# Router matmuls in four column tiles, another order of copies and weight pieces in the slot loop, and earlier loads of the last layer's rows

### What is the reference?

```python
# local/global attention: 4 batches, 8 heads, 512 local and 32 global positions, head width 64
s_g  = scale * q_g @ k_all^T                     # global rows see all 544 keys
out_g = softmax(s_g) @ v_all
s_l  = [scale * q_l @ k_g^T, where(|i - j| <= 32, scale * q_l @ k_l^T, -1e9)]
out_l = softmax(s_l) @ v_all
x = concat(out_g, out_l) as 2176 rows of 512

# mixture of 8 experts, 512 -> 1024 -> 512, one expert per row
logits = x @ w_gate
e_idx  = argmax(logits);  gate_w = softmax(logits)[e_idx]
eom    = sigmoid(x @ w_output_gate)
for e in range(8):
    out[e_idx == e] = gate_w * eom[:, e] * (relu(x[e_idx == e] @ w1[e]) @ w2[e])

# last layer, 512 -> 2048 -> 512
h = out @ w_in
g = where(h > 0, h, exp(min(h, 0)) - 1)
return g @ w_out
```

### What was edited?

The router copies its transposed blocks into a ring of six buffers. The four matmuls of a group write to four column tiles of the array, 32 output rows each, with gate weights padded by zeros to 32 columns, and a matmul with a fixed 0/1 matrix (`stack`, made by GpSimd) adds the four parts while it turns the logits back. VectorE instead of ScalarE copies the logits. The pieces of expert 1 split inside the router begin at unit 13 and are seven; before they began at unit 8 and were eight. In the slot loop ScalarE copies relu and the next slot's rows ahead of the second batch of pieces, and `hT` behind it in its own slot instead of at the head of the next; VectorE follows. The second half of the pieces is loaded and split in the order `SECOND`. The first three row tiles of the last layer are loaded by ScalarE's queue in the slot loop (three buffers), and chunk 0 waits for its weight pieces two at a time.

```diff
+    SECOND = [HALF + n // 2 + n % 2 * (HALF // 2) for n in range(HALF)]
...
+    XB = 6
+    xTr, _ = place(base + 2 * JW * 4 - XB * BANK * 4, "xT_route", [P, XB, BANK], F32)
+    qrow, qk_end = place(base + 2 * JW * 4 - 4 * BANK * 4, "q_rows", [P, 2, QT, 2, D], F32)
+    krow, qk_end = place(qk_end, "k_rows", [P, 2, QT, 2, D], F32)
+    assert qk_end == base + 2 * JW * 4
...
-    LT, at = place(hrow_at, "logitsT", [2 * E, 2, BANK], F32)
+    LT, at = place(hrow_at, "logitsT", [P, 2, BANK], F32)
...
-    wg, at = place(at, "w_gates", [P, KD, 2 * E], F32)
+    wg, at = place(at, "w_gates", [P, KD, 4 * E], F32)
+    stack, at = place(at, "sum_of_parts", [P, 2 * E], F32)
...
+        X2_FIRST = [5, 6, 0]
+        Y_EARLY = TT - 3
+        assert 4 + E <= Y_EARLY <= TT
...
-        U_SPLIT, EARLY = 8, HALF
+        assert 4 * E * KD == P
+        U_SPLIT, EARLY = 13, 7
...
-                for n in range(HALF):
-                    load_piece(e, HALF + n, w2[one, n * P:(n + 1) * P, :].rearrange("o p c -> (o p) c"))
+                for n, q in enumerate(SECOND):
+                    r = q - HALF
+                    load_piece(e, HALF + n, w2[one, r * P:(r + 1) * P, :].rearrange("o p c -> (o p) c"))
...
-            for t in range(4):
-                sp.wait_ge(s_yst, 16 * (YPAD + t + E))
-                load_y(t, t % 2, t, t < 2)
...
+            pool.wait_ge(s_rc, 10 + B)
+            nc.gpsimd.memset(stack[:, :], 0.0).then_inc(s_steps, 1)
+            pool.wait_ge(s_steps, 8)
+            for k in range(KD):
+                nc.gpsimd.affine_select(out=stack[:, :], in_=stack[:, :], compare_op=ALU.not_equal, fill=1.0,
+                                        base=-4 * E * k, pattern=[[-1, 2 * E]], channel_multiplier=1
+                                        ).then_inc(s_stack, 1)
+                pool.wait_ge(s_stack, k + 1)
...
+                if n == PIECES - XB:
+                    act.wait_ge(s_rL, GROUPS)
...
             def slot(s, first=False):
                 if not first:
-                    slot_hth(s - 1)
                     new, more = job_after(s - 1)
                     with act.If(new):
                         split_part(more, 1)
+                slot_relu(s)
+                slot_xth(s + 1)
+                if not first:
                     new, more = job_after(s)
                     with act.If(new):
                         split_part(more, 0)
-                slot_relu(s)
-                slot_xth(s + 1)
+                slot_hth(s)
...
-            with act.Fori(1, SLOTS) as s:
+            with act.Fori(1, Y_EARLY) as s:
+                slot(s)
+            act.wait_ge(s_yst, 16 * (YPAD + 2 + E))
+            for t, (row, arrived) in enumerate(((y2a, s_y2[0]), (y2b, s_y2[1]), (y2c, s_y2c))):
+                act.dma_start(row[:, :], y_sorted[t * P:(t + 1) * P, :]).then_inc(arrived, 16)
+            with act.Fori(Y_EARLY, SLOTS) as s:
                 with act.If(s <= last):
                     slot(s)
...
+            for n in range(3):
+                x2_hi(n, n, X2_FIRST[n])
...
+            def route_LT(c):
+                dve.wait_ge(s_rL, c + 1)
+                if c >= 2:
+                    dve.wait_ge(s_rB, c - 1)
+                w = unit_width(c)
+                dve.tensor_copy(LT[:, c % 2, 0:w], bank(RL_B[c % 2], w)).then_inc(s_LT, 1)
...
+                if k == 3 and c > 0:
+                    route_LT(c - 1)
...
             def slot(s, first=False):
                 if not first:
-                    slot_htl(s - 1)
                     new, more = job_after(s - 1)
                     with dve.If(new):
                         split_part(more, 1)
+                slot_xtl(s + 1)
+                if not first:
                     new, more = job_after(s)
                     with dve.If(new):
                         split_part(more, 0)
-                slot_xtl(s + 1)
-                if not first:
                     slot_y(s - 1)
+                    slot_htl(s)
 
             for n in range(EARLY, PIECES):
                 expert1_lo(n)
...
-            def route_L(u):
-                c, k = UNITS[u]
+            def route_L(c):
                 w = unit_width(c)
-                if u == KD:
+                if c == 1:
                     pe.wait_ge(s_max, LAST)
-                if k == 0 and c >= 2:
+                if c >= 2:
                     pe.wait_ge(s_LT, c - 1)
-                pe.wait_ge(s_rTc[u % 2], u // 2 + 1)
-                m = pe.matmul(bank(RL_B[c % 2])[0:2 * E, 0:w], wg[:, k, :], xTr[:, u % 2, 0:w],
-                              start=(k == 0), stop=(k == KD - 1))
-                if k == KD - 1:
-                    m.then_inc(s_rL, 1)
+                for z in range(2):
+                    pe.wait_ge(s_rTc[z], KD // 2 * (c + 1))
+                for k in range(KD):
+                    m = pe.matmul(bank(RL_B[c % 2])[4 * E * k:4 * E * (k + 1), 0:w], wg[:, k, :],
+                                  xTr[:, (c * KD + k) % XB, 0:w], start=True, stop=True)
+                m.then_inc(s_rL, 1)
 
             def route_back(c):
                 pe.wait_ge(s_LT, c + 1)
                 for t in range(unit_width(c) // P):
                     at = (4 * c + t) * 2 * E
-                    m = pe.transpose(bank(RB_B)[:, at:at + 2 * E], LT[:, c % 2, t * P:(t + 1) * P],
-                                     ident[0:2 * E, 0:2 * E])
+                    m = pe.matmul(bank(RB_B)[:, at:at + 2 * E], LT[:, c % 2, t * P:(t + 1) * P], stack[:, :],
+                                  start=True, stop=True)
                 m.then_inc(s_rB, 1)
 
             def unit(u):
 
                 c, k = UNITS[u]
-                route_L(u)
+                if k == 2 and c > 0:
+                    route_back(c - 1)
                 if u + 2 < len(UNITS):
                     route_T(u + 2)
-                if k == 2 and c > 0:
-                    route_back(c - 1)
+                if k == KD - 1:
+                    route_L(c)
 
 
             attn_P(DUOS - 1, 3)
             attn_O(DUOS - 1, 2)
             pe.wait_ge(s_wg, 32)
+            pe.wait_ge(s_wgz, 1)
+            pe.wait_ge(s_stack, KD)
             route_T(0)
...
+            def x2_rows_T(b, row):
                 for k in range(KD):
-                    a = pe.transpose(bank(X2_B[n % 2])[:, k * P:(k + 1) * P], y2row[n % 2][:, k * P:(k + 1) * P],
-                                     ident[:, :])
+                    a = pe.transpose(bank(b)[:, k * P:(k + 1) * P], row[:, k * P:(k + 1) * P], ident[:, :])
                 a.then_inc(s_T2, 1)
+
+            def x2_T(m, z):
+                pe.wait_ge(s_y2[z], m * 8 + z * 8)
+                pe.wait_ge(s_x2l, m - 1)
+                x2_rows_T(X2_B[z], y2row[z])
 
             sort(10, 11, OR_B, ohr2, rhs_o)
             pe.wait_ge(s_xtl, last + 2)
-            x2_T(0, 0, first=True)
-            x2_T(1, 1, first=True)
+            for n, (row, arrived) in enumerate(((y2a, s_y2[0]), (y2b, s_y2[1]), (y2c, s_y2c))):
+                pe.wait_ge(arrived, 16)
+                x2_rows_T(X2_FIRST[n], row)
             slot_Y(last)
-            x2_T(2, 2)
-            x2_T(3, 3)
-            pe.wait_ge(s_lo, E * PIECES + PIECES)
-            pe.wait_ge(s_y, last + 2)
-            pe.wait_ge(s_orow, 1)
...
-                pe.wait_ge(s_x2l, c * 4 + 4)
+                pe.wait_ge(s_x2l, c * 4 + 3)
                 for f in range(KF2):
+                    if isinstance(c, int) and c == 0 and f % (PC // P) == 0:
+                        pe.wait_ge(s_lo, E * PIECES + HALF + 2 * (f // (PC // P) + 1))
                     last_U(g + f, f, w, z)
                     if f >= F_X2 and f < F_X2 + 4:
-                        x2_T(c * 4 + (4 + f - F_X2), f - F_X2)
+                        n = f - F_X2
+                        x2_T(c * 4 + (3 + n), (n + 1) % 2)
                     if f >= 2:
                         if isinstance(c, int) and c == 0:
+                            if f == 2:
+                                pe.wait_ge(s_y, last + 2)
+                                pe.wait_ge(s_orow, 1)
                             pe.wait_ge(s_lo, (E + 1) * PIECES + (f - 2) + 1)
                         last_Z(g + (f - 2), f - 2, tiles, tile)
                 last_Z(g + (KF2 - 2), KF2 - 2, tiles, tile)
```

More of the change, by code:

```diff
@@ L77, in local_global_attention_moe_elu @@
     x2h1, _ = place(at, "x2T_hi1", [P, KD, BANK], F32R)
-    xTr, _ = place(at + 2 * PC * 4, "xT_route", [P, 2, BANK], F32)
     stage_a, at = place(at, "stage_a", [P, 4, PC], F32)
@@ L105, in local_global_attention_moe_elu @@
     at = base + JW * 4
-    qrow, at = place(at, "q_rows", [P, 2, QT, 2, D], F32)
-    krow, at = place(at, "k_rows", [P, 2, QT, 2, D], F32)
+    XB = 6
[3 more added lines that the diff above has]
+    assert qk_end == base + 2 * JW * 4
     vrow, at = place(at, "v_rows", [P, 2, 2, QT, D], F32)
@@ L114, in local_global_attention_moe_elu @@
     qT, at = place(at, "qT", [P, 2, SL], F32)
```

(89 more changed lines are left out.)

### What did one profiled run look like?

How to read it: one execution, slowest core, us unless ns; L and a number is a source line. 1 busy time by engine, 2 the same in 40 slices (tenths; PEclk the granted TensorE clock), 3 DMA queues, 4 the chain that set the end, 5 groups by cost and what they waited for, 6 DMA issues and landing times.

```text
span 885.6 us, 17113 instructions
## 1 busy us (share of the span) xinstructions
PE 811.2 (92%) x4926; PEld 656.6 (74%) x4927; DVE 433.3 (49%) x1136; ACT 409.8 (46%) x950; POOL 75.1 (8%) x149
## 2 busy tenths in 40 slices
PE   5888888983999999998997999999999999999995
PEld 3566656532788888886886889888899988888994
DVE  2565666548626266457426555334434434343441
ACT  5788788551216345355334454433343433333342
POOL 5000000000011111111110000100010010001001
PEclk9999999995999999999998999999999999999998
DMA  8677776753015276268417311000010100011000
GB/s 205 146 180 169 173 175 151 264 199 98 25 47 176 97 237 225 88 207 289 146 41 226 122 45 49 36 1 24 25 48 1 48 36 0 12 36 47 0 24 36
DMA packets 112479, 91.93 MB, mean 104 GB/s; under 512 B 79104, under 2 KB 83200, under 8 KB 112448
## 3 DMA queue, kind: packets, MB, share of 16 engines
q1 hardware_dynamic: 107408, 75.02, 29.9%
q0 software_dynamic: 5040, 16.52, 5.1%
HBM read 76.30 MB, written 15.20 MB: 103 GB/s over the span
## 4 chain that ended last, share of the span: by engine, by line
PE 76%; SPq 7%; ACT 5%; DVE 4%; DMA 3%; issue 3%; ACTq 1%; POOL 0%; DVEq 0%
PE ps L1414 21%; PE ps L1424 21%; PE ps L1347 12%; PE ps L1368 11%; PE ps L1357 2%; PE ps L1270 2%; SPq L370 2%; DMA stage_a<-in_moe_w 2%; ACT scores L620 1%; SPq L339 1%; PE ps L1393 1%; ACT weights_hi L630 1%; SPq L368 1%; PE ps L1258 1%; SPq L366 1%
## 5 line engine op out<-in xcount | busy, mean ns | idle before, releaser
L768 ACT ACTIVATE h_relu<-ps 128x384 f32<-128x384 f32 (+1 forms) x80 | 42.7, 534 | 165.0 <-DVE h_min L1109 165.0
L1414 PE MATMUL ps<-x2T_hi,weights_hi 128*128 128x384 f32 (+1 forms) x320 | 114.6, 358 | 1.8 <-DVE x2T_lo L1089 1.8
L1414 PE MATMUL ps<-x2T_lo,weights_hi 128*128 128x384 f32 (+1 forms) x320 | 114.3, 357 | 0.0
L1414 PE MATMUL ps<-x2T_hi,weights_lo 128*128 128x384 f32 (+1 forms) x320 | 114.2, 357 | 0.0
L1424 PE MATMUL ps<-weights_hi,elu_hi 128*128 128x512 f32 x272 | 108.5, 399 | 0.0
L1424 PE MATMUL ps<-weights_hi,elu_lo 128*128 128x512 f32 x272 | 107.2, 394 | 0.0
L1424 PE MATMUL ps<-weights_lo,elu_hi 128*128 128x512 f32 x272 | 107.0, 393 | 0.0
L1113 DVE SCALAR_TENSOR_TENSOR h_relu<-h_min,h_relu 128x384 f32<-128x384 f32 (+1 forms) x80 | 49.0, 612 | 90.7 <-ACT h_min L769 90.7
L1109 DVE TENSOR_SCALAR h_min<-ps 128x384 f32<-128x384 f32 (+1 forms) x80 | 48.7, 609 | 76.0 <-PE ps L1414 76.0
L860 DVE TENSOR_TENSOR weights_lo<-stage_a,weights_hi 128x512 f32 (+1 forms) x80 | 51.4, 688 | 52.0 <-ACT weights_hi L630 52.0
L1116 DVE TENSOR_TENSOR elu_lo<-h_relu,elu_hi 128x384 fp32r<-128x384 f32 (+1 forms) x80 | 48.9, 612 | 50.7 <-ACT elu_hi L771 50.7
(11 more groups left out here) (227 smaller groups left out, 1434.5 us busy)
## 6 DMA issues: line engine op xcount, KB each, us to landing
stage_a<-in_moe_w SPq DMA_DIRECT2D x64, 256.0 KB, 3.1
stage_b<-in_moe_w SPq DMA_DIRECT2D x48, 256.0 KB, 5.0
v_windows<-in_v_l SPq DMA_DIRECT2D x30, 256.0 KB, 3.8
y_sorted<-y_row POOLq DMA_DIRECT2D x20, 256.0 KB, 2.4
q_rows<-in_q_l SPq DMA_DIRECT2D x32, 128.0 KB, 2.7
k_rows<-in_k_l SPq DMA_DIRECT2D x32, 128.0 KB, 2.7
v_rows<-in_v_l SPq DMA_DIRECT2D x16, 256.0 KB, 2.9
x_rows<-x_tiles SPq DMA_DIRECT2D x4, 1024.0 KB, 8.4
```

The lines of the kernel that those rows point to most:

```text
L768: act.activation(rl[:, f % 2, 0:w], bank(U_B[f % 2], w), ACT.Relu).then_inc(s_rl, 1)
L1414: a = pe.matmul(bank(U_B[f % 2], w), wt[:, k * F2 + f * P:k * F2 + (f + 1) * P], x[:, k, 0:w], start=(k == 0 and x is x2h[z] and wt is wh) ...
```

### How long did it take before?

| | before |
|---|---|
| median of 3 runs | 890.61 us |
| profiled execution | 887.2 us, span 885.6 us, mean granted clock 0.97 |
| PE busy | 811.2 us (92%) |
| VectorE (DVE) busy | 433.3 us (49%) |
| ScalarE (ACT) busy | 409.8 us (46%) |
| GpSimd (POOL) busy | 75.1 us (8%) |
| DMA | 91.93 MB, mean 104 GB/s |

### What happened to the run time?

Faster: a run takes 1.6% less time than it did.

The changed kernel takes 874.87 us (median of 4 runs, 873.73 to 876.49) against 890.76 us for the kernel before: ratio 0.9835, 95% interval 0.981 to 0.9861, so 15.9 us less by the medians. (The ratio is a little above the quotient of the two medians, 0.982; it stands for 14.7 us, 1.7%.) The profiled execution took 873.73 us, the shortest of its four; that of before took 887.2 us, a little less than the shortest of its timed runs (887.44 us), so the two traces differ by 13.4 us (spans 885.6 and 872.2 us) and not by 15.9.

The account below looks back on a forecast made before the run. The prediction took TensorE to bound the kernel nearly everywhere; 8.5 (router) + 3.5 (slot loop) + 9 (last layer) = 21 us off 890.6 gave about 870 us, range 863 to 879.

Parts of the forecast that it names:

- the router's term: Router logit matmuls, 16.5 us in sequence, overlap on four column tiles: 8.5 us saved (6 to 11).
- Slot loop: At one change of expert, relu copied ahead of the weight pieces: 3.5 us of the 6.7 us lost saved.
- Last layer: Early rows and three ready tiles remove wait, slow clock and gap: 4.6 + 1.9 + 2.6, about 9 us.
- the gap behind it: Between the last second-layer product and the last layer's start: 2.6 us, to be removed.
- The loss that was feared: Column tiles do not overlap, copies stall, gap before the last layer becomes a weight wait: near 893 us; slower 0.03.

### Why was the prediction right in the total and wrong in the router?

The forecast was 870 us (863 to 879), faster, by 8.5 us in the router, 3.5 us in the slot loop and 9 us ahead of the last layer. Measured were 874.87 us against 890.76, ratio 0.9835 (0.981 to 0.9861): 15.9 us by the medians, 14.7 by the ratio, where 21 us were forecast. The total lies in the range, 4.9 us above the likeliest case, because two of the three terms came near; the router's term lies outside its own range of 6 to 11 us.

**The main cause of the measured gain** is that two waits of TensorE went, one for the relu copy at a late change of expert in the slot loop (3.5 us) and one for the first sorted rows of the last layer (4.6 us), and the slow clock behind each went with them: the products behind the waits had taken 7.65 and 7.42 us and now take 5.76 and 5.6. The stretch from the first product of the last slot to the first second-half product of the last layer fell from 35.9 to 28.45 us, and the slots from 229.1 to 224.5 us: 12 of the 13.4 us between the profiles. With only the three row loads put back behind the weight pieces, the kernel took 882.84 us, a ratio to the kernel before of 0.9938 instead of 0.9835; with only the old order of copies and pieces put back it took 879.96 us, ratio 0.9902.

**Step that failed: the router's size.** The forecast took 8.5 us from overlapping column tiles, with transposes, copies and late weight pieces as the new pace. The overlap came in full: 32 matmul instructions took 5.1 us of TensorE's time instead of 16.5. But the stretch from the attention's end to the counts fell only from 30.26 to 27.93 us in the profile, and to between 26.1 and 27.9 us over four kernels with this router: 2.3 to 4.1 us for 8.5. With the router part alone the kernel took 886.06 us against 889.08, 3.0 us.

In the profile of after TensorE's busy time in this stretch fell from 27.23 to 20.34 us, and its idle time rose from 3.03 to 7.59 us. Two things were mis-sized. First, the late pieces do not just set a pace: they stand in VectorE's fixed order ahead of the copy that TensorE needs next. TensorE waited 2.1 and 2.0 us for it, did almost nothing from 184 to 186 us, and was then granted 0.50 of its clock, the 1.2 GHz level, so four matmuls took 1.94 instead of 1.07 us. With no piece in the router the busy time was 16.87 us, the stretch took 20.81 us, 9.5 us under the kernel before, and so the forecast's size was right for a router without pieces. With the copy alone moved ahead of the pieces the stretch took 24.19 us. Second, the sum had no term for the matmul that adds the four parts: it takes 4.5 us at full clock (6.2 us in after), where the plain transposes took 1.9 us.

The Trainium skill, "TensorEngine Tiling (Array Packing)", section Performance Considerations, says that tiling speeds up TensorE but not the emptying of PSUM, and that copies may then become the bottleneck. The trace agrees in part: the 4.6 us of new waits on TensorE are all for a copy out of PSUM, but with no weight piece ahead of them the same copies held TensorE up for 0.9 us only. Its section Overview gives, as a theoretical speedup, up to 4 times for a dimension of 32 or fewer; this trace has 16.5 / 5.1 = 3.2 times over all groups and, at the full clock, 0.99 us on the chain for a group where four matmuls took 0.96 us each, 3.9 times.

**What the forecast did not ask: where the pieces would go.** The kernel with no piece in the router reached the counts 7.1 us sooner and still took 873.51 us, the same. VectorE then had 16 pieces in a row (9.72 us) ahead of the second slot's rows, TensorE waited 3.88 us for them, and its clock fell once more: 3.9 of the 7.1 us went back there. The rest went on one product at the lower clock late in the slot loop (1.6 us) and an attention that ended 1.2 us later, for which the traces show no cause in the edit. So what the router gains is in good part owed to the start of the slot loop, and that the totals came out equal is partly chance.

**Slot loop: right mechanism, size about right.** Forecast 3.5 us, measured 4.6 in the profile of after. The relu copy no longer waits, the slot still waits 1.9 us for the weights of its first product, as was said; what was underrated is that the shorter wait can leave the clock at its full rate, as in the profile of after (the product took 5.76 us, not 7.65). That part is luck of the execution: of five traces with the new order two have 7.36 us for this product behind the same wait, which would leave 3.0 us. With the old order of copies and pieces put back the slots took 229.0 us again, 4.5 us more than in after.

**Last layer: right mechanism, a little too large.** Forecast 9 us, measured 7.4. The 4.6 us wait for rows, the slow product and the gap behind it are gone. The forecast left out what comes next in line: `hT_lo`, the low part of the last transposed relu, which VectorE makes behind four weight pieces and the scaling of the slot before (1.7 us), and a weight piece of the second half (0.5 us). Together 2.2 us, more than the 1.6 us missing.

**The loss that was feared did not come.** The forecast's way to it was that the column tiles do not overlap, the six copies behind the transposes stall, and a wait for last-layer weights takes the place of the old gap. The tiles overlapped, TensorE waited 0.3 us for such a copy, and 0.5 us for the weights.

**What stays open.** The attention ended 1.4 us later in the profile of after than in that of before. Over eight traces it ended between 169.75 and 173.50 us, and a kernel with the old buffer layout was at 172.63 us, so nothing ties it to the change, but no run was made to settle it. The kernel without the router part took 880.13 us, 5.5 us above the changed kernel by the ratios, but with intervals that touch; that is more than the 2.3 us of the router in the traces, and goes in its profile with two first products at the lower clock (7.36 us each). Whether all its runs had them is not known. The parts of the router change (column tiles, six buffers, VectorE's copy, later and fewer pieces) were not run apart; before, TensorE waited only 0.4 us for copies in the router, so the pieces did not hold it up there. The new order of the second half's pieces, the three tiles made ready together and the waits by pairs were not run apart from the early rows either: what is shown is that without the early rows the whole gain ahead of the last layer goes.

### What carries over to other kernels?

A product made faster on one engine is worth what the next engine's fixed order lets through. List what stands ahead of the copy that empties the result, and put filler work (weight pieces here) behind the copy, not ahead of it; moving one copy cut the stretch to 24.2 us from 26.1 to 27.9, with all filler kept. An added matmul that puts the parts of a split product together belongs in the sum (here 4.5 us for 1.9). Filler that leaves one stage appears in the next, so size both. A transfer whose data have long been ready does not belong in a queue that waits for free buffers: taken out of it, it landed about 72 us ahead of its use, and put back it cost 9.1 us.

### What was not expected of the hardware?

- Equal code in the router lost the clock at different moments: with identical waits of 2.1 us, the profile of after shows 0.60 in the window from 186 us, and that with the router part alone, whose router began 2.1 us later, 1.00 until 190 us, about 2 us longer. Their stretches differ by 1.7 us (27.93 and 26.27 us), of which TensorE's busy time is 1.4 us (20.34 and 18.94 us).
- The same 1.9 us wait ahead of one first product was followed by 5.8 us for that product in three profiles and 7.36 us in two. A short wait can cost nearly its own length again, and differences of 2 us between single profiles are not to be explained by an edit alone.
- Three row transfers of 256 KB wanted 3.3 to 4.5 us to land in the middle of the slot loop and 6.6 to 7.6 us behind the weight pieces at its end.
